# A fused attention and two-MLP kernel on one core: last-column copies on ScalarE, meetings one step later, x2 load before a store, x and g lowest in SBUF

**Profiler page.** How to read it: one execution, slowest core, us unless ns; L and a number is a source line. 1 busy time by engine, 2 the same in 40 slices (tenths; PEclk the granted TensorE clock), 3 DMA queues, 4 the chain that set the end, 5 groups by cost and what they waited for, 6 DMA issues and landing times.

```text
span 944.5 us, 17521 instructions
## 1 busy us (share of the span) xinstructions
PE 922.5 (98%) x7062; PEld 768.8 (81%) x7062; DVE 536.8 (57%) x778; ACT 358.2 (38%) x760; POOL 303.8 (32%) x246
## 2 busy tenths in 40 slices
PE   6799999999999999999999999999999999999998
PEld 6789888888888888888788888888888888888887
DVE  7898986667666766213874553463473373364332
ACT  4456554444444445335464123123223223213212
POOL 6688654545454544323451011011001001101000
PEclk9999999999999999999999999999999999999999
DMA  9864442233223321004321000010000001000000
GB/s 245 250 180 127 115 115 75 60 88 103 75 59 105 80 73 50 21 5 151 93 68 67 1 34 34 1 34 33 1 34 34 1 8 61 0 1 34 1 1 33
DMA packets 32943, 60.19 MB, mean 64 GB/s; under 512 B 6112, under 2 KB 19936, under 8 KB 32864
## 3 DMA queue, kind: packets, MB, share of 16 engines
q1 hardware_dynamic: 27152, 50.89, 18.6%
q10 hardware_dynamic: 5712, 8.20, 3.0%
HBM read 47.46 MB, written 9.44 MB: 60 GB/s over the span
## 4 chain that ended last, share of the span: by engine, by line
PE 86%; DVE 6%; ACT 3%; issue 2%; DMA 1%; POOL 1%; SPq 0%; ACTq 0%; DVEq 0%; POOLq 0%
PE acc L1053 32%; PE bank L1037 11%; PE bank L1039 11%; PE bank L1038 11%; PE pair L1038 5%; PE pair L1037 5%; PE pair L1039 5%; DVE cum L690 2%; DVE ki L707 1%; PE pair L1106 1%; DVE ki L714 1%; ACT att L500 1%; PE pair L1135 1%; PE pair L1164 1%; DMA x<-x_dram 1%
## 5 line engine op out<-in xcount | busy, mean ns | idle before, releaser
L1053 PE MATMUL acc<-gs,w_dn 128*128 128x512 f32 (+1 forms) x1512 | 357.5, 382 | 0.7 <-POOL gs L930 0.7
L1053 PEld LDWEIGHTS acc<-gs,w_dn 128*128 128x128 f32 x1512 | 272.8, 188 | 55.7 <-POOL gs L930 1.5
L930 POOL TENSOR_TENSOR gs<-act_g,gs 128x512 fp32r<-128x512 f32 (+1 forms) x96 | 122.3, 1274 | 203.6 <-ACT gs L534 203.4
L1037 PE MATMUL bank<-xs,w_up 128*128 128x512 f32 (+1 forms) x480 | 180.1, 375 | 6.5 <-POOL w_up L917 2.3
L1039 PE MATMUL bank<-xs,w_up 128*128 128x512 f32 (+1 forms) x480 | 176.6, 368 | 0.0
L1038 PE MATMUL bank<-xs,w_up 128*128 128x512 f32 (+1 forms) x480 | 176.6, 368 | 0.0
L777 DVE SCALAR_TENSOR_TENSOR act_g<-act_u,bank 128x512 f32<-128x512 f32 (+1 forms) x112 | 68.0, 607 | 133.1 <-ACT act_u L526 132.4
L847 DVE TENSOR_TENSOR act_u<-act_u,bank 128x512 f32<-128x512 f32 x72 | 49.5, 688 | 149.1 <-ACT act_u L594 149.1
L526 ACT ACTIVATE act_u<-bank,half 128x512 f32<-128x512 f32 (+1 forms) x112 | 70.0, 625 | 136.2 <-PE bank L1039 136.1
L1037 PEld LDWEIGHTS bank<-xs,w_up 128*128 128x128 f32 x480 | 90.3, 188 | 25.3 <-DVE state L738 3.7
L598 ACT ACTIVATE gs<-act_g 128x512 fp32r<-128x512 f32 x72 | 45.5, 632 | 157.7 <-DVE act_g L853 157.7
(11 more groups left out here) (119 smaller groups left out, 1113.9 us busy)
## 6 DMA issues: line engine op xcount, KB each, us to landing
rkn<-in_rkN SPq DMA_DIRECT2D x22, 384.0 KB, 4.1
rkt<-in_rkT SPq DMA_DIRECT2D x44, 192.0 KB, 3.6
val<-in_valN SPq DMA_DIRECT2D x22, 256.0 KB, 2.9
dec<-in_decT SPq DMA_DIRECT2D x48, 97.5 KB, 2.7
x<-x_dram SPq DMA_DIRECT2D x6, 768.0 KB, 4.3
x_dram<-xo SPq DMA_DIRECT2D x5, 768.0 KB, 4.2
out<-xo SPq DMA_DIRECT2D x5, 768.0 KB, 3.2
raw_dn<-in_w_out SPq DMA_DIRECT2D x14, 192.0 KB, 4.9
```

The costliest lines, as they stand in the source:

```text
L930: pool.tensor_tensor(gs[:, f % GRING, 1, tok], act_g[:, f % 2, tok], gs[:, f % GRING, 0, tok].bitcast(F32), ALU.subtract).then_inc(s_glo, 1)
L1037: pe.matmul(dst, w_hi, x_hi, start=first, stop=False)
L1053: last = pe.matmul(ps_o[m][:, tok], w[:, wp, m * P:(m + 1) * P], gs[:, f % GRING, xp, tok], start=f == 0 and a == 0, stop=f == nf - 1 and ...
```

**Timings so far.**

| what | value |
|---|---|
| median of 3 runs | 948.69 us |
| the profiled execution's own time | 946.26 us |
| its span in the trace | 944.5 us |
| TensorE busy, whole span | 922.5 us (98%) |
| TensorE weight loads busy | 768.8 us (81%) |
| VectorE busy, whole span | 536.8 us (57%) |
| ScalarE busy | 358.2 us (38%) |
| GpSimd busy | 303.8 us (32%) |
| granted TensorE clock | 1.00 in all stretches |
| VectorE busy from 20 to 120 us | 88.9 of 100 us |
| TensorE busy from 500 to 800 us | 300.0 of 300 us |

**Reference program.**

```python
for t in range(S):                       # B=4, H=8, S=768, D=48
    cur = einsum('bhd,bhe->bhde', u * k[t], v[t])
    y[t] = einsum('bhd,bhde->bhe', r[t], state + cur)
    state = w[t][..., None] * state + einsum('bhd,bhe->bhde', k[t], v[t])
x = y as [3072 tokens, 384]
h = x @ w_in;  x = (h * clip(h + 3, 0, 6) / 6) @ w_out          # 384 -> 2048 -> 384
xn = x / sqrt(mean(x * x) + 1e-6) * rms_g
out = (silu(xn @ w_gate) * (xn @ w_val)) @ w_out2                # 384 -> 1536 -> 384
```

**Modification.**

- `xs` and `gs` are allocated first, then `w_up` and `w_dn`, the attention's tiles and `w_x`; the rest (`raw`, `act_u`, `act_g`, `xo`, the small ones) comes last, above a filler as long as what the attention's tiles reach beyond those that take their place.
- `keep_last`, the copy of the last column of a group's scan, is made by ScalarE in INV1 instead of by VectorE in PREP; the scan of the group two later in the same slot waits for it.
- `sum_bonus` moves from INV1 into PREP, ahead of `prep_k`.
- All phases of `half_a` come one slice later, and `prep_scan(3)` comes ahead of them.
- `load_x2(0)` is queued before `store_x2(PASSES - 2)`.
- `half` is set first of all on VectorE, and ScalarE's first use of it comes before its DMA issues.
- `sum_bank` uses bank 1 instead of bank 0 for groups 1 to 3.

```diff
+        xs = sb("xs", [P, 2, 2, KT, TT], F32R)
+        gs = sb("gs", [P, GRING, 2, TT], F32R)
         raw_mem = ExitStack()
...
         w_up = sb("w_up", [P, NF1, 2, KT * P], F32R)
         w_dn = sb("w_dn", [P, NF1, 2, DM], F32R)
-        raw = sb("raw", [P, SRING, KT * P])
-        xs = sb("xs", [P, 2, 2, KT, TT], F32R)
-        act_u = sb("act_u", [P, 2, TT])
-        act_g = sb("act_g", [P, 2, TT])
-        gs = sb("gs", [P, GRING, 2, TT], F32R)
-        xo = sb("xo", [P, KT, TT])
...
+        gap = sb("gap", [P, 1448])
+
+        raw = sb("raw", [P, SRING, KT * P])
+        act_u = sb("act_u", [P, 2, TT])
+        act_g = sb("act_g", [P, 2, TT])
+        xo = sb("xo", [P, KT, TT])
...
-            return ps_o[2] if g == 0 else ps_h[0]
+            return ps_o[2] if g == 0 else ps_h[g < B]
...
-        half_a = {3: [(MEET, 1)], 5: [(PREP, 1)], 6: [(INV1, 1), (INV2, 1)],
-                  7: [(MEET, 2)], 8: [(PREP, 2)], 9: [(INV1, 2)], 10: [(INV2, 2)],
-                  11: [(MEET, 3)], 12: [(PREP, 3)], 13: [(INV1, 3)]}
+        half_a = {4: [(MEET, 1)], 6: [(PREP, 1)], 7: [(INV1, 1), (INV2, 1)],
+                  8: [(MEET, 2)], 9: [(PREP, 2)], 10: [(INV1, 2)], 11: [(INV2, 2)],
+                  12: [(MEET, 3)], 13: [(PREP, 3)], 14: [(INV1, 3)]}
...
-            store_x2(PASSES - 2)
...
             load_x2(0)
+            store_x2(PASSES - 2)
             store_x2(PASSES - 1)
...
+            def keep_last(g):                      # on ScalarE
+
+                act.wait_ge(s_cum, g + 1)
+                act.activation(last[0:DP, g % LASTS, :], cum[0:DP, slot(g), :, :, T:T1].rearrange("p a b t -> p (a b t)"),
+                               ACT.Copy).then_inc(s_last, 1)
...
+                if phase == INV1 and g + 3 < GROUPS:
+                    keep_last(g + 3)
...
+            for g in range(2):
+                keep_last(g)
             split_up(0)
...
+                if f in (1, 4):
+                    keep_last((2, 3)[f // 4])
...
+                need(dve, s_last, g - 1)           # in prep_scan
...
                     if g + 2 < GROUPS:
+                        sum_bonus(g + 2)           # VectorE, PREP
                         prep_k(g + 2)
                     if g + 3 < GROUPS:
                         prep_scan(g + 3)
-                        keep_last(g + 3)
-                if phase == INV1 and g + 2 < GROUPS:
-                    sum_bonus(g + 2)
...
+                if f == 0:
+                    sum_bonus(2)
...
+                if f == 3:
+                    prep_scan(3)
                 for phase, g in half_a.get(f, ()):
                     attention(phase, g, 0)
-                if f == 3:
-                    prep_scan(3)
-                    keep_last(3)
-                    prep_inv(3, 0)
-                if f == 4:
-                    prep_inv(3, 1)
+                if f in (4, 5):
+                    prep_inv(3, f - 4)
```

More of the change, by code:

```diff
@@ L82, in build @@
         w_dn = sb("w_dn", [P, NF1, 2, DM], F32R)
-        raw = sb("raw", [P, SRING, KT * P])
-        xs = sb("xs", [P, 2, 2, KT, TT], F32R)
-        act_u = sb("act_u", [P, 2, TT])
-        act_g = sb("act_g", [P, 2, TT])
-        gs = sb("gs", [P, GRING, 2, TT], F32R)
-        xo = sb("xo", [P, KT, TT])
-        rms_s = sb("rms_s", [P, KT])
-        half = sb("half", [P, 1])
-        ones = sb("ones", [P, P], F32R)
         attn_mem = ExitStack()
@@ L121, in build @@
         last = sa("last", [P, LASTS, PAIRS * PB])
-        rk_t = [xo[:, g, :].rearrange("p (a t) -> p a t", a=PAIRS) for g in range(PLACED)]
         upper = att[:, 0, 0, 0:2, :].rearrange("p a t -> p (a t)")
@@ L131, in build @@
         nt = sb("nt", [P, TT])
+        gap = sb("gap", [P, 1448])
[3 more added lines that the diff above has]
+        xo = sb("xo", [P, KT, TT])
+        rms_s = sb("rms_s", [P, KT])
+        half = sb("half", [P, 1])
+        ones = sb("ones", [P, P], F32R)
+        rk_t = [xo[:, g, :].rearrange("p (a t) -> p a t", a=PAIRS) for g in range(PLACED)]
         ps_h = [ctx.enter_context(nc.psum_tensor(f"bank{i}", [P, 512], F32)) for i in range(2)]
@@ L619, in place_val3 @@
                                ACT.Copy).then_inc(s_val3, 1)
+            act.wait_ge(s_half, 1)
+            act.activation(y3[:, 0, 0:1], half[:, :], ACT.Copy)
             for g in range(2):
@@ L626, in _ @@
             act.dma_start(u_h[0:DP, :, :, :], u_heads).then_inc(ldH, 16)
-            act.wait_ge(s_half, 1)
-            act.activation(y3[:, 0, 0:1], half[:, :], ACT.Copy)
             for g in range(2):
@@ L692, in prep_scan @@
                                        ALU.mult, ALU.add).then_inc(s_cum, 1)
-            def keep_last(g):
-                dve.wait_ge(s_cum, g + 1)
-                dve.tensor_copy(last[0:DP, g % LASTS, :], cum[0:DP, slot(g), :, :, T:T1].rearrange("p a b t -> p (a b t)")).then_inc(s_last, 1)
             def prep_inv(g, part):
@@ L858, in tile2 @@
                                       gs[:, f % GRING, 0, :].bitcast(F32), ALU.subtract).then_inc(s_hlo, 1)
+            dve.memset(half[:, :], 0.5).then_inc(s_half, 1)
             for q in range(2):
@@ L863, in _ @@
             dve.memset(first1[:, :, :, 0:1], 1.0).then_inc(s_first1, 1)
-            dve.memset(half[:, :], 0.5).then_inc(s_half, 1)
             dve.wait_ge(s_first1, 2)
@@ L875, in _ @@
             for g in range(2):
-                keep_last(g)
-            for g in range(2):
                 x1_lo(g, 0)
@@ L880, in _ @@
             prep_scan(2)
-            keep_last(2)
             for f in range(NF1):
                 hidden(0, f)
+                if f == 0:
+                    sum_bonus(2)
                 if f < 2:
                     prep_inv(2, f)
-                if f == 1:
-                    sum_bonus(2)
                 if f == 2:
                     prep_k(2)
+                if f == 3:
+                    prep_scan(3)
                 for phase, g in half_a.get(f, ()):
                     attention(phase, g, 0)
-                if f == 3:
-                    prep_scan(3)
-                    keep_last(3)
-                    prep_inv(3, 0)
-                if f == 4:
-                    prep_inv(3, 1)
+                if f in (4, 5):
+                    prep_inv(3, f - 4)
             run1(1, cycles(1), 1)
```

**Effect.** Run time went down by 1.3%.

The kernel after takes 938.16 us, the median of 4 runs (935.07 to 939.01), against 949.76 us before; the ratio is 0.9866, with a 95% interval of 0.9831 to 0.9901. Five more executions gave 0.9863 (0.9838 to 0.9888). By the means of the executions that is 12.7 us (11.6 us by the medians), faster as forecast, but nearly three times the 4.5 us of the forecast.

The account below looks back on a forecast made before the run. The prediction took TensorE to bound nearly all of the kernel and summed 948.7 - 2.0 (x2 load) - 1.2 (schedule) - 1.3 (layout) = 944.2 us, with a range of 938.0 to 949.5.

Parts of the forecast that it names:

- The bound: Whole kernel: TensorE bounds nearly all of it, busy for 922.5 of 944.5 us.
- three places: The attention-bound first 120 us, the hand-over to the second MLP, and the speed of the matmuls themselves.
- The schedule, priced at 1.2 us: First 120 us: VectorE loses the last-column copy and fills early idle time, state-update waits may shrink; minus 1.2 us.
- The x2 load, priced at 2.0 us: Hand-over to the second MLP: load queued ahead of the store, so TensorE's wait for the norm goes; minus 2.0 us.
- The layout, priced at 1.3 us: 432 matmuls with w_x, 7 ns slower each, 3.0 us in all; somewhat under half counted, minus 1.3 us.
- The strongest way to the other side, 20 us: If weights above xs are slow, some 2950 other full-size matmuls pay 7 ns too: 20 us, time about 965 us.
- The base of the sum: The time of the kernel before from which the three terms were subtracted: 948.7 us.

Follow-up runs that it names:

- the schedule part alone: Kernel after with the old layout and the old place of the x2 load; ratio 0.9923 to the kernel before.
- the layout alone: Kernel before with only the new order of the tiles in SBUF; ratio 0.9956.
- the three parts alone: Layout, x2 load and schedule, each timed without the other two against the kernel before; ratios 0.9956, 0.9973 and 0.9923.
- filler matmuls: Kernel after with 3 filler matmuls ahead of scores(0) and 7 instead of 3 ahead of scores(1); ratio 0.9867 to the kernel before.
- its three edits alone: Kernel before with only earlier bonus sums, only later phases, or only last-column copies on ScalarE; ratios 0.9957, 0.9981 and 0.996.

**Why the direction was right and the size wrong.**

The main cause of the gain is the attention's schedule in the first 137 us: the last-column copies are off VectorE, where they were held beside GpSimd's instructions, and the early slices no longer stand behind waits for the attention's work. With the schedule part alone the kernel took 943.50 us against 950.18 us, a ratio of 0.9923, so 7.3 us; the layout alone gave 0.9956 (4.2 us, with an interval of 2.3 to 6.1; 3.2 us are seen in the trace), and the earlier x2 load 0.9973 (2.6 us). Their product is 0.9853, and the whole change measured 0.9866 and 0.9863, the same within the intervals.

- **The bound.** The prediction said that TensorE bounds the kernel and that three places could win. That held: the three parts alone account for the whole gain.
- **The schedule, priced at 1.2 us: this is the step that failed; it measured 7.3 us.** The prediction priced VectorE's last-column copy by one row, 0.17 us, and called eight of them under 1 us. That row was an exception: of the 24 copies the median takes 979 ns, because a copy that starts beside a GpSimd instruction lasts until that one ends. The eight copies from 22.9 to 109.5 us take 5.2 us instead of the 1.4 us of that price. With the copies on ScalarE alone the ratio was 0.996 (mean 3.0 us lower); with VectorE doing the same as a reduction, 0.166 us each, it was 0.9973. The Trainium skill has the rule (SBUF — State Buffer, Who interferes with whom): a copy can take the port pair that VectorE shares with GpSimd, the second to come fully blocks, and a reduction never contends. The trace agrees: the copy at 66.77 us ends 0.02 us after GpSimd's instruction, and the reduction isn't held (0.14 to 0.17 us in all 24).
- **A move that the prediction left out.** It never priced the bonus sums' move, though ScalarE waited 13.4 us for them in four waits before, and in program order the relu gates stand behind. Alone the earlier sums gave 0.9957; the phases one slice later gave 0.9981. Both shorten the same stretch, slices 1 to 6 of the first pass, from 15.8 us to 13.2 and 13.3 us. So the early sums help only where the phases stand in their old place: with the sums put back late in the kernel after, it took 936.07 us, against 937.50 us unchanged.
- **The x2 load, priced at 2.0 us.** The mechanism was right; the term was 2.7 us in pass 6 (63.5 to 60.8 us), since the matmuls' starts around the wait lay 2.15 us further apart than without it and slower steps beside it cost most of the rest, and more where the stop of TensorE was followed by 3.4 us at 1.2 GHz. That fall happened in 6 of 14 profiled executions with the old place of the load and cost them another 1.6 us.
- **The layout, priced at 1.3 us.** The count was right (432 matmuls), and 7 ns was about right by the starts (233.3 to 226.7 ns, 2.9 us). It was more than halved for want of a cause. The cause is the distance of the weights from the streamed tile, modulo 256 bytes: w_x lay 64 beyond a multiple, and all tiles of the new layout lie at a multiple. With 192 bytes of filler and no other edit the kernel took the same step (226.7 ns, ratio 0.9969).
- **The strongest way to the other side, 20 us.** It supposed that weights above xs are slow. They are not: in the new layout all lie above it at 226.7 ns. But the layout could have cost time: with xs and gs 64 bytes higher all matmuls of 512 columns are spaced 228.9 ns; 2.2 ns times their 3384 is 7.4 us, an estimate. That kernel's one execution took 952.89 us.
- **The base of the sum.** The profile of before was an execution at a full clock, 946.26 us; the mean of 99 timed ones is 950.2 us. The profiles after are mostly at 0.991 to 0.996. Comparing these two profiles alone would have shown 1.3 us at the end of pass 1, and hidden most of the schedule's gain. The stretch from the second gate of pass 0 to the fourth of pass 2 shows it: 113.4 us before, 107.3 us after.

What stays open: why the distance matters inside the chip, and why filler matmuls that raise the mean clock from 0.994 to 0.996 don't shorten the time. The first wasn't taken further; for the second, executions at a like mean clock (0.996) took 937.7 to 938.8 us with the fillers and 935.1 us without, so the fillers seem to cost what they give back, but where they do wasn't looked for. Open too is how the schedule's 7.3 us divide: its three edits alone shorten the first 137 us by 3.4, 3.0 and 4.1 us, together by 7.6 us.

**What to carry to other kernels.**

Price an instruction by the spread of all its executions (min, median, max), not by one row, and look at what GpSimd runs beside it: here a small VectorE copy took six times its length (0.98 instead of 0.17 us), and a reduction over an axis of 1 did the same work unheld. It pays only where VectorE is in the chain: past 137 us the held copies cost nothing. In a chain over three in-order engines look for the wait that a critical instruction stands *behind*, on each engine, and expect two edits that fill the same gap to overlap. Where a matmul group is a few ns slower than its sisters, compare addresses modulo 256 between its weights and its streamed tile before looking for contention.

**What the runs showed of the hardware that was not expected.**

- The distance of weights and streamed tile modulo 256 bytes sets the spacing of fp32r matmuls of 512 columns: 226.7 to 227.2 ns at 0, 233.3 at 64, 232.6 at 128, 228.9 at 192. Moving both together by 64 bytes changed nothing.
- A VectorE COPY of 112x8 elements took 0.15 to 0.18 us alone (73 of them) and 0.51 to 0.99 us beside a GpSimd instruction (215), ending 0.03 us behind it; the same as a TENSOR_REDUCE took 0.14 to 0.17 us throughout.
- The same kernel ran between a mean granted clock of 0.987 and 1.000, and took 954 to 946 us. The clock fell to 1.2 GHz for 6.8 to 17.1 us between 13 and 39 us in 19 of the 20 profiled executions. In the kernel after TensorE was busy for 13.5 of the first 20 us, with matmuls of 2 to 128 columns, and the clock fell at 13.7 us; in the kernel before it was busy for 14.0 of them and the clock did not fall, so what decides stays open. It fell again for 3.4 us behind a stop of 2.0 us at about 455 us in 6 of the 14 executions that have that stop, and in none of the 6 without it.
